# Batch 2's block means from high and low parts of the values, one half step on, and identity products between the key turns

**Profiler page.** One profiled execution on the slowest core, in us unless ns is written; L12 is line 12 of the kernel. 1 busy time (PEld: TensorE's weight loads), 2 busy tenths in 40 slices (PEclk: granted clock), 3 DMA queues, 4 the chain that ended last, 5 costly groups with the idle time before them and its releaser, 6 DMA issues.

```text
span 586.3 us, 10013 instructions
## 1 busy us (share of the span) xinstructions
PE 566.3 (97%) x3666; PEld 493.2 (84%) x3667; DVE 225.2 (38%) x437; ACT 212.7 (36%) x398; POOL 205.5 (35%) x174
## 2 busy tenths in 40 slices
PE   6999999999999999999999999999899999999993
PEld 5577889888999888999999998887778888888873
DVE  3496535455446332114622242316768032600000
ACT  4476434444446221132222234240243443334431
POOL 4427251222465300031323307000347454644442
PEclk9999999999999999999999999999799999999998
DMA  9999932211433300012122015300166223211110
GB/s 213 187 219 233 201 80 67 57 38 37 144 107 109 91 36 37 19 36 73 37 91 72 2 45 189 108 18 37 36 246 234 78 71 125 72 54 36 38 54 20
DMA packets 86714, 53.44 MB, mean 91 GB/s; under 512 B 46479, under 2 KB 77199, under 8 KB 86672
## 3 DMA queue, kind: packets, MB, share of 16 engines
q1 hardware_dynamic: 84352, 45.52, 30.0%
q0 software_dynamic: 2320, 7.34, 3.6%
HBM read 46.56 MB, written 6.55 MB: 91 GB/s over the span
## 4 chain that ended last, share of the span: by engine, by line
PE 91%; DVE 4%; issue 2%; DMA 1%; SPq 1%; POOL 1%; ACT 0%; POOLq 0%; DVEq 0%
PE ps L879 12%; PE ps L881 11%; PE ps L880 11%; PE ps L1153 8%; PE ps L1155 8%; PE ps L1154 7%; PE ps L897 6%; PE ps L899 6%; PE ps L898 6%; PE ps L830 2%; PE ps L783 2%; PE ps L856 2%; PE ps L1179 2%; PE ps L925 2%; PE ps L806 2%
## 5 line engine op out<-in xcount | busy, mean ns | idle before, releaser
L879 PE MATMUL ps<-xTh,wh 128*128 128x384 f32 x384 | 133.0, 346 | 0.0
L881 PE MATMUL ps<-xTh,wl 128*128 128x384 f32 x384 | 128.8, 335 | 0.0
L880 PE MATMUL ps<-xTl,wh 128*128 128x384 f32 x384 | 128.5, 335 | 0.0
L664 POOL TENSOR_TENSOR wl<-wraw,wh 128x1024 fp32r<-128x1024 f32 x24 | 58.8, 2452 | 183.2 <-ACT wh L1300 183.2
L879 PEld LDWEIGHTS ps<-xTh,wh 128*128 128x128 f32 x384 | 72.2, 188 | 2.5 <-issue 2.0
L880 PEld LDWEIGHTS ps<-xTl,wh 128*128 128x128 f32 x384 | 72.2, 188 | 0.0
L881 PEld LDWEIGHTS ps<-xTh,wl 128*128 128x128 f32 x384 | 72.1, 188 | 0.0
L1313 ACT ACTIVATE th<-ps 128x384 f32<-128x384 f32 x48 | 23.6, 491 | 115.5 <-PE ps L881 115.5
L897 PE MATMUL ps<-woh,ah 128*128 128x512 f32 x144 | 57.3, 398 | 0.6 <-DVE acts L1601 0.6
L1592 DVE SCALAR_TENSOR_TENSOR u<-th,ps 128x384 f32<-128x384 f32 x48 | 26.6, 553 | 80.0 <-ACT th L1313 80.0
L899 PE MATMUL ps<-woh,al 128*128 128x512 f32 x144 | 56.2, 391 | 0.0
(11 more groups left out here) (215 smaller groups left out, 909.0 us busy)
## 6 DMA issues: line engine op xcount, KB each, us to landing
staged<-in_moe_w SPq DMA_DIRECT2D x24, 512.0 KB, 3.9
wraw<-in_moe_w_gate SPq DMA_DIRECT2D x24, 256.0 KB, 3.1
wraw<-in_moe_w_val SPq DMA_DIRECT2D x24, 256.0 KB, 3.5
vw<-in_v SPq DMA_DIRECT2D x20, 192.0 KB, 5.1
kraw<-in_k SPq DMA_DIRECT2D x12, 256.0 KB, 4.8
qraw<-in_q SPq DMA_DIRECT2D x12, 256.0 KB, 5.1
vraw<-in_v SPq DMA_DIRECT2D x6, 512.0 KB, 6.3
woraw<-in_moe_w_out SPq DMA_DIRECT2D x12, 256.0 KB, 4.6
```

The lines of the kernel that those rows point to most:

```text
L664: pool.tensor_tensor(wl[:, r, :, :], wraw[:, r, :, :], wh[:, r, :, :].bitcast(F32), ALU.subtract)\
L879: pe.matmul(o, wh[:, n % 2, part, col], xTh[b][:, t, tok], start=(t == 0), stop=False)
L880: pe.matmul(o, wh[:, n % 2, part, col], xTl[b][:, t, tok], start=False, stop=False)
L881: mm = pe.matmul(o, wl[:, n % 2, part, col], xTh[b][:, t, tok], start=False, stop=(t == KT - 1))
```

**Starting point.**

| what | value |
|---|---|
| time, median of 3 | 590.45 us |
| the profiled execution's own time | 588.09 us |
| its span | 586.3 us |
| TensorE busy (PE) | 566.3 us, 97% |
| VectorE (DVE), ScalarE (ACT), GpSimd (POOL) busy | 225.2, 212.7, 205.5 us |
| mean granted clock of TensorE, as a share of full speed | 0.99 |
| L856, the sums of the values, fp32, 512 columns | 24 instructions, median 592 ns each |
| L664, GpSimd's low part of a weight block (128 x 1,024) | 24 of 2,452 ns |
| L678, GpSimd's copy of the means to two windows, in the first 60 us | 6 of 1,043 ns |

**Task.**

```python
def _attn_ref(q, k, v):                                  # (2, 8, 768, 64) each
    block, window = (32, 16)
    k_sum = k.reshape(B, H, nb, block, D).max(axis=3)
    v_sum = v.reshape(B, H, nb, block, D).mean(axis=3)   # the block means
    ...
    scores_all = concatenate([scores_l_m, scores_s + log(block)])
    a = exp(scores_all - max); a = a / (sum(a) + 1e-09)
    return np.matmul(a, np.concatenate([v, v_sum], axis=2))

x = attention output as (1536, 512)
g = x @ w_gate; silu = g * (1.0 / (1.0 + np.exp(-g)))
x = (silu * (x @ w_val)) @ w_out                         # d_ff = 1536
# then 8 experts of 1024: the one with the largest logit for each token, scaled
```

**Patch.** Batch 1: three identity products follow the second and the fourth key turn, 9 instead of 15 stand ahead of the first scores, and the six behind them are gone. The sum of the values, still in fp32, is issued in three parts, one for each third of the tokens, with the turn of query tile 1 ahead of the last part. It goes to the bank of the values' product instead of the bank of the turns.

Batch 2: ScalarE writes the values in the rounded type (`high_v`) where the keys lay, VectorE subtracts them from the raw values (`low_v`), and the sum is built from 12 products of these two parts with a rounded copy of the constants, in the bank of the values' product, between half steps 10 and 11. The scores of the first unit of batch 2 follow half step 8 instead of half step 7.

```diff
--- before.py
+++ after.py
@@ -111,14 +111,16 @@
 
 
 
-    TURN_ORDER = [("k", i) for i in range(TPB)] + [("q", 0), ("sum", 0), ("q", 1), ("q", 2), ("q", 3)]
+    TURN_ORDER = [("k", i) for i in range(TPB)] + [("q", 0), ("q", 1), ("sum", 0), ("q", 2), ("q", 3)]
     for t in range(4, TPB + 1):
         TURN_ORDER += [("x", t - 4), ("q", t)]
     TURN_ORDER += [("x", TPB - 3), ("x", TPB - 2), ("k", TPB), ("k", TPB + 1), ("x", TPB - 1)]
-    TURN_ORDER += [("k", TPB + i) for i in range(2, TPB)] + [("sum", 1)]
+    TURN_ORDER += [("k", TPB + i) for i in range(2, TPB)]
     for n in range(UPB, UNITS):
         if n % G == 0 and n // G + 1 < NT:
             TURN_ORDER += [("q", n // G + 1)]
+        if n == UPB:
+            TURN_ORDER += [("sum", 1)]
         if n % G == 1 and n // G > TPB:
             TURN_ORDER += [("x", n // G - 1)]
     TURN_ORDER += [("x", NT - 1)]
@@ -153,6 +155,9 @@
         wl = at("wl", GATE + 16 * KB, [P, 2, 2, BANK], F32R)
         kraw = at("kraw", X1, [P, CHUNKS, J, H, D])
         vraw = at("vraw", X1 + 12 * KB, [P, CHUNKS, H, J, D])
+
+        vh = at("vh", X1, [P, CHUNKS, H, J, D], F32R)
+        vl = at("vl", X1 + 12 * KB, [P, CHUNKS, H, J, D], F32R)
         xTh = [at(f"xTh{b}", o, [P, KT, S], F32R) for b, o in enumerate((X0, X1))]
         xTl = [at(f"xTl{b}", o + 12 * KB, [P, KT, S], F32R) for b, o in enumerate((X0, X1))]
         X2R = TPB
@@ -228,6 +233,7 @@
         nmax = own("nmax", [P, G, HG])
         den = own("den", [P, HG])
         rden = own("rden", [P, HG])
+        blockmean_r = own("blockmean_r", [P, 2 * NBLK - BPC], F32R)
         wr = own("wr", [P, KT, 2 * E])
         upper = own("upper", [P, P], BF16)
         ones = own("ones", [P, P], BF16)
@@ -298,6 +304,9 @@
         v_in = [sem(f"v_in{c}") for c in range(CHUNKS)]
         vw_in = [sem(f"vw_in{t}") for t in range(NT)]
         sums_out = sem("sums_out")
+        mean_r = sem("mean_r")
+        v_high = sem("v_high")
+        v_split = sem("v_split")
         q_in = [sem(f"q_in{r}") for r in range(2)]
         turn_filled = sem("turn_filled")
         turn_emptied = sem("turn_emptied")
@@ -392,7 +401,7 @@
             kind, i = what
             if kind == "k":
                 return i if i < TPB else i % 2
-            return TURN_B
+            return PV_B if kind == "sum" else TURN_B
 
         def turn_before(what):
 
@@ -687,9 +696,8 @@
             split_x(4)
             split_x(5)
             low_w(2)
-            place_sums(1, 0, 2)
             low_w(3)
-            place_sums(1, 2, TPB)
+            place_sums(1, 0, TPB)
             for n in range(4, 6):
                 low_w(n)
             for i in range(TPB - 2):
@@ -845,16 +853,29 @@
                 pe.wait_ge(norm_done, G * (t + 1))
                 turn(("x", t), x_flat, KT)
 
-            def sum_values(b):
+            def sum_values(c):
 
                 pe.wait_ge(built, CONSTS)
-                need(pe, turn_emptied, turn_before(("sum", b)))
+                pe.wait_ge(v_in[c], 16)
+                lo = NBLK - BPC - c * BPC
+                for j in range(J):
+                    mm = pe.matmul(ps[0:NBLK, turn_bank(("sum", 0)), :], blockmean[:, lo:lo + NBLK], vraw[:, c, :, j, :],
+                                   start=(c == 0 and j == 0), stop=(c == CHUNKS - 1 and j == J - 1))
+                if c == CHUNKS - 1:
+                    mm.then_inc(turn_filled, 1)
+
+            def sum_parts():
+
+                pe.wait_ge(mean_r, 1)
+                pe.wait_ge(norm_done, UPB)
                 for c in range(CHUNKS):
-                    pe.wait_ge(v_in[c], 16 * (b + 1))
+                    pe.wait_ge(v_split, c + 1)
                     lo = NBLK - BPC - c * BPC
                     for j in range(J):
-                        mm = pe.matmul(ps[0:NBLK, TURN_B, :], blockmean[:, lo:lo + NBLK], vraw[:, c, :, j, :],
-                                       start=(c == 0 and j == 0), stop=(c == CHUNKS - 1 and j == J - 1))
+                        pe.matmul(ps[0:NBLK, turn_bank(("sum", 1)), :], blockmean_r[:, lo:lo + NBLK], vh[:, c, :, j, :],
+                                  start=(c == 0 and j == 0), stop=False)
+                        mm = pe.matmul(ps[0:NBLK, turn_bank(("sum", 1)), :], blockmean_r[:, lo:lo + NBLK], vl[:, c, :, j, :],
+                                       start=False, stop=(c == CHUNKS - 1 and j == J - 1))
                 mm.then_inc(turn_filled, 1)
 
             def half_step(h):
@@ -979,15 +1000,17 @@
 
             for i in range(TPB):
                 turn_k(i)
+                if i % J == J - 1 and i < TPB - 1:
+                    keep_warm(PV_B, 3)
             turn_q(0)
-            keep_warm(PV_B, 15)
+            keep_warm(PV_B, 9)
             pe.wait_ge(built, 3)
             scores(0)
             scores(1)
             sum_values(0)
-            keep_warm(PV_B, 3)
+            sum_values(1)
             turn_q(1)
-            keep_warm(PV_B, 3)
+            sum_values(2)
 
 
             for t in range(TPB - 1):
@@ -1025,10 +1048,9 @@
             half_step(5)
             turn_k(TPB + 5)
             half_step(6)
-            sum_values(1)
             half_step(7)
+            half_step(8)
             scores(UPB)
-            half_step(8)
             half_step(9)
             for n in range(UPB, UNITS):
                 s = UNIT_STEP + n - UPB
@@ -1037,6 +1059,8 @@
                     scores(n + 1)
                 if ("q", n // G + 1) in TURN and n % G == 0:
                     turn_q(n // G + 1)
+                if n == UPB:
+                    sum_parts()
                 half_step(2 * s + 1)
                 turn_weights(n)
                 if n > UPB:
@@ -1265,8 +1289,13 @@
             def copy_sums(b):
                 act.wait_ge(turn_filled, TURN["sum", b] + 1)
                 need(act, sums_out, TPB * b)
-                act.activation(vsum[:, :, 0:D], ps[0:NBLK, TURN_B, :].rearrange("p (h d) -> p h d", h=H),
+                act.activation(vsum[:, :, 0:D], ps[0:NBLK, turn_bank(("sum", b)), :].rearrange("p (h d) -> p h d", h=H),
                                ACT.Copy).then_inc(turn_emptied, 1)
+
+            def high_v(c):
+                act.wait_ge(v_in[c], 32)
+                act.wait_ge(turn_filled, TURN["k", 2 * TPB - 1] + 1)
+                act.activation(vh[:, c, :, :, :], vraw[:, c, :, :, :], ACT.Copy).then_inc(v_high, 1)
 
             def copy_q(t):
                 act.wait_ge(turn_filled, TURN["q", t] + 1)
@@ -1350,8 +1379,8 @@
                     edge_keys(0, i // J)
             copy_q(0)
             exponentials(0)
+            copy_q(1)
             copy_sums(0)
-            copy_q(1)
             for t in range(TPB - 1):
                 exponentials(G * t + 1)
                 copy_q(t + 2)
@@ -1380,8 +1409,9 @@
             high_w(2)
             edge_keys(1, 2)
             tanh(3)
-            copy_sums(1)
             high_w(3)
+            for c in range(CHUNKS):
+                high_v(c)
             tanh(4)
             exponentials(UPB)
             for n in range(UPB, UNITS):
@@ -1391,6 +1421,8 @@
                     copy_q(n // G + 1)
                 if n < UNITS - 1:
                     exponentials(n + 1)
+                if n == UPB:
+                    copy_sums(1)
                 if s % 2 == 0:
                     high_w(s // 2 + 1)
                 if n % G == 1:
@@ -1714,6 +1746,8 @@
                                   iota_tok[:, 0:TPB].unsqueeze(2).to_broadcast([P, TPB, 2]), ALU.mult)\
                    .then_inc(sel_first_done, 1)
 
+            dve.wait_ge(built, CONSTS)
+            dve.tensor_copy(blockmean_r[:, :], blockmean[:, :]).then_inc(mean_r, 1)
             for c in range(CHUNKS):
                 sum_keys(c, 0)
             extend_keys(0)
@@ -1740,9 +1774,19 @@
                 if s == CHUNKS:
                     extend_keys(1)
                 gated(s)
+            def low_v(c):
+                dve.wait_ge(v_high, c + 1)
+                dve.tensor_tensor(vl[:, c, :, :, :].rearrange("p h j d -> p (h j d)"),
+                                  vraw[:, c, :, :, :].rearrange("p h j d -> p (h j d)"),
+                                  vh[:, c, :, :, :].rearrange("p h j d -> p (h j d)").bitcast(F32), ALU.subtract)\
+                   .then_inc(v_split, 1)
+
             masked(UPB)
+            low_v(0)
             gate(UNIT_STEP - 1)
+            low_v(1)
             gated(UNIT_STEP - 1)
+            low_v(2)
             for n in range(UPB, UNITS):
                 s = UNIT_STEP + n - UPB
                 gate(s)
```

**Outcome.** Change in run time: -1.2%.

The changed kernel took 582.52 us (median of 4 runs, 582.3 to 584.4), the kernel before in the same comparison 590.64 us (4 runs, 589.92 to 591.84). The ratio is 0.9878, 95% interval [0.9848, 0.9909]: 8.1 us between the medians, 7.2 us by the ratio and 5.4 to 9.0 us by its interval.

A forecast was written before the change was run, and what follows sets the result against it. TensorE, busy 97% of the span, was taken as the bound where the change acts. Gains of 1.1 + 1.4 + 2.5 = 5.0 us turn 590.45 into 585.4 us, range 583.4 to 588.3 us.

The forecast's parts named there:

- Batch 2's sum, 2.5 us: Batch 2's sum on TensorE: twelve rounded 512-column products take 2.8 us instead of 5.26 us, 2.5 us gained.
- No new wait there: Batch 2: copies and subtractions, about a microsecond each, start after half step 7, about 8 us ahead, and finish just in time.
- the way to the other side: Batch 2: six new operations delay tanh, gate and masked scores, costing about 6.5 us, 592 us; chance of slower 0.03.
- Six products fewer behind the first sum, 1.4 us: After the first sum, six identity products of 0.234 us each go: 1.4 us gained.
- The first scores 1.1 us sooner: At the start, 9 identity products instead of 15 let scores start at about 14.05 instead of 15.16 us: 1.1 us gained.
- the products now placed between key turns stand in time in which TensorE waits for the keys' transfer: At the start, identity products between key turns fill TensorE's wait for the keys' transfer; no gain or cost was counted.
- The shift was to stay as it is in all later stages: After both changed places, all later stages follow TensorE and shift as a whole; no further gain or loss was counted.

The follow-up runs named there:

- the changed kernel's third profile: The changed kernel again, beside the one without its six products between key turns; 583.24 us, ratio 0.9894 to the kernel before.
- The three comparisons: The changed kernel against the kernel before, three times: 582.52 us (ratio 0.9878), 582.92 us (0.9877) and 583.24 us (0.9894).

**Why the prediction had most of its terms right and its sum too small.**

The main cause of the gain is less work for a TensorE that is busy for 97% of the span: where both kernels had the full clock from the start on, it is worth 4.9 us (a shift of 4.85 us behind both changed places: the seventh tanh at 86.15 instead of 91.00 us), against the 5.0 us forecast. Here is that tanh in the changed kernel's third profile, the one with the early clock:

```profile
86.15 0.49 ACT L1342 ACTIVATE th<-ps 128x384 f32<-128x384 f32 x1 [3.63 <-PE ps L902]
```

In the two other traces of the changed kernel, whose clock rose late, 4.3 and 4.5 us of it were left. Two effects of the granted clock come beside it, and the prediction had neither. The six identity products between the key turns keep the shortened start from losing its gain: the changed kernel without them took 585.17 us, with them 583.24 us on the same chip. And a low stretch of the clock near 416 us was shorter, worth 0.9 us between the first two traces. The two overlap, as the stretch was long again in both profiles without the products, so they are not to be added up. The 4.9 and the 0.9 us make 5.8 us. The three comparisons gave 7.2, 7.3 and 6.3 us by the ratio, and 5.8 us is inside the interval of each; what may be there beyond it stays open.

**Batch 2's sum, 2.5 us: right.** The block means of batch 2 by twelve rounded products were to take 2.8 us instead of 5.26 us. The twelve took 2.86 us in the trace, and the shift over this stretch was 2.49 us; with the batch 2 part alone, the start left as it was, it was 2.47 us. The granted clock was 1.00 throughout here.

**No new wait there: right but for a quarter of a microsecond.** The copies and subtractions were expected just in time, and the way to the other side was that half steps and the sum wait for all six. VectorE finished its last subtraction 0.8 us before the product that needs it, in the timeline of the changed kernel. What did appear is TensorE's wait of 0.26 us for GpSimd's low part of weight block 2 ahead of half step 8. In the kernel before the sum stood between GpSimd's start on this block (70.15 us) and the half step, and hid the work of GpSimd, which ended at 72.50 us, before the sum did. The shift of 2.49 us is after that wait.

**Six products fewer behind the first sum, 1.4 us: right.** From the first scores to those behind the sum the kernel before takes 23.60 - 15.16 = 8.44 us, the changed one 21.57 - 14.64 = 6.93 us: 1.5 us.

**The first scores 1.1 us sooner: right only where the clock is up.** With 9 identity products instead of 15 ahead of them, the first scores were to start at 14.05 instead of 15.16 us. The step took TensorE's speed at the start from the one trace of the kernel before, where the clock is full from 5 us on. In the first profiled execution of the changed kernel the key turns ran at half speed until about 9 us, the keys were complete at 14.49 us instead of 13.93 us, and the scores started 0.5 us sooner. In another execution of the same kernel, with an early clock, they started at 14.20 us, 1.0 us sooner.

**What failed: "the products now placed between key turns stand in time in which TensorE waits for the keys' transfer", counted as nothing.** They do stand there and delay nothing in an execution with an early clock: 6.29 to 7.12 us, with 0.63 us idle behind them. But they were not worth nothing. In an execution of the changed kernel without them the granted clock fell to 0.51 from 8 to 12 us and 0.52 from 12 to 15 us, and the first scores came at 15.82 us, later than in the kernel before; in one with them the clock was 1.00 and the scores came at 14.20 us. The mean granted clock of the single executions bears this out. Without these products it is 0.988 or below in 12 of 63 executions of the kernel before, in 4 of 12 of the change without them and in 5 of 12 of the kernel with the batch 2 part alone; in the 34 executions of all kernels that have them it is never below 0.990. Those 12 executions of the kernel before have a median of 590.84 us, the other 51 one of 588.88 us. The products may also help where the clock rises late: with the old start and a late clock the scores came at 16.61 us, and with the six products added to it, late too, at 15.29 us; these are single executions, and the clock was full from 13.5 us on in the one and from 9 us on in the other, so part of it can be the draw. Added to the old start, with its 15 products, the six brought 0.6 us, which its interval does not separate from nothing; in the shortened start the medians side by side are 1.9 us apart. Of these 1.9 us the pair of traces has 1.6 us at the start; the longer low stretch near 415 us without the products adds 0.8 us in that pair, and an extra low stretch near the end, with them, takes 1.7 us back. How the 1.9 us arise in ordinary executions is therefore shown by this one pair only, and the fall of the clock cannot be all of it: the four executions of the shortened start without the products that have a mean clock of 0.984 took 584.2 to 584.6 us, no longer than the median of the other eight, 585.4 us.

**Also left out: the low stretch of the clock while the experts begin.** The shift was to stay as it is in all later stages. The two kernels reach the stretch with a shift of 4.49 us and leave it with 5.40 us. Here are the windows of the unchanged kernel in its second profile,

```profile
416.00:420.00 4.00, 2.50 (x21) 2.42 (x20) 2.38 (x9) 2.07 (x4) 2.78 (x3) 0.77 0.24 63
420.00:424.00 4.00, 4.00 (x10) 2.94 (x10) 3.29 (x21) 0.00 (x0) 1.70 (x2) 0.50 0.26 68
424.00:428.00 4.00, 3.79 (x17) 2.98 (x16) 0.69 (x1) 0.60 (x1) 0.94 (x1) 0.88 0.48 152
```

and of the changed kernel:

```profile
412.00:416.00 4.00, 2.49 (x19) 2.30 (x17) 2.38 (x5) 1.99 (x4) 3.31 (x3) 0.95 0.22 66
416.00:420.00 4.00, 4.00 (x15) 3.12 (x14) 2.77 (x21) 0.33 (x1) 1.18 (x2) 0.62 0.24 66
420.00:424.00 4.00, 3.81 (x17) 2.87 (x16) 0.98 (x2) 0.27 (x1) 0.94 (x1) 1.00 0.62 221
```

The third number from the right is the granted clock; 1.00 is 2.4 GHz and 0.50 is 1.2 GHz. From 416 to 428 us the unchanged kernel is granted 0.77, 0.50 and 0.88, so 4 x (0.23 + 0.50 + 0.12) = 3.4 us of full clock are missing; from 412 to 424 us the changed one is granted 0.95, 0.62 and 1.00, 4 x (0.05 + 0.38) = 1.7 us missing. The time came out 0.9 us shorter; part of the stretch is time in which TensorE is not busy (2.50 of 4.00 us from 416 to 420 us). Why the stretch is shorter is not shown: it was short in all three profiles of the change and in those of each of its two parts alone, and long in both of the kernel before, in that of the kernel before with the products added, and in both of the change without them. The executions without a profile agree: the mean granted clock is 0.992 or 0.993 in 12 of 16 of the changed kernel and 0.992 in 2 of 63 of the kernel before, and these two are among its quickest (586.91 and 587.29 us). The mean is no proof, though, as a late first rise does not lower it.

**Did the prediction hold?** Its mechanism did: the shifts of 4.3 and 4.5 us, and 4.9 us in the trace with the early clock, are its 5.0 us within 0.7 us. Its time did not: 582.52 us is below its range, and two clock effects that it counted as nothing are what the runs show in the place of the missing part. Three comparisons gave ratios of 0.9878, 0.9877 and 0.9894; the forecast, 585.4 / 590.45 = 0.9914, lies above the intervals of the first two and inside that of the third, [0.9869, 0.9919]. In these three comparisons the kernel before has a median of 590.18 us in 26 executions and the changed kernel one of 583.02 us in 16, 7.2 us apart. That ordinary executions of the kernel before lose at the start what its first profiled execution, 588.09 us against a median of 590.64 us, did not lose is not shown: the second profiled execution was ordinary in its comparison, 588.76 us against 588.88 us, and had the early clock too.

**What to carry to other kernels.**

Before a step of a forecast counts filler products (products whose result nobody uses) as free, look at how long TensorE runs at each clock around them: time the same operation at several places (eight passes of a key turn in 1.09 or in 1.97 us), in more than one execution. When filler ahead of a critical operation is cut, try some of it in the gaps that a transfer leaves anyway; here it delayed nothing where the clock was up, and no profile with it had the low clock between 10 and 15 us. And compare the profiled execution's own time with the median before you add up rows: here it was 2.5 us below it, half of the gain forecast. The median of the unchanged kernel itself moved by 1.8 us between comparisons, so a difference is read within one.

**What the runs showed of the hardware.**

The granted clock at the start differs between executions of one and the same kernel. Profiles of the changed kernel show eight passes of the first key turns in 1.97 us twice and in 1.09 us once, and the first scores at 14.64, 14.83 and 14.20 us. The Trainium skill, page "TensorE: Matmul & The Clock Gate", section "What's actually happening" in Part 1, says of this that the number of slow products at the start varies from run to run of the same kernel; by that, one trace is one draw, and these traces agree.

The clock can rise and fall again within the start. In both profiles of the change without products between the key turns, TensorE did eight passes in 1.09 us from about 5.2 us on, then sat idle for 1.31 us until 7.6 us, and turned later keys in 1.97 us for eight passes; in none of the five profiles with identity products in the gaps did the clock fall there, though in four of them it rose only between 8 and 10 us, so that one alone, with the clock full from 5 us on, puts it to the test. But the kernel before kept the full clock through the same key turns and gaps in both of its profiles: eight passes of 1.09 us, then 1.31 us idle, twice over. What decides between the two is not shown.

The mean granted clock of an execution misses a late first rise: with the batch 2 part alone the profiled execution has a mean of 0.994, the highest of all executions, and the slowest start of all profiles, with key turns at 1.97 us and scores at 16.61 us. The lengths of the instructions tell it where the clock column does not.

A block sum of 512 columns in fp32 took 5.26 us for six products, 0.88 us each; two rounded products for each of them took 2.86 us, 0.48 us a pair. Splitting into high and low parts was 1.8 times as fast on TensorE, for 2.94 us of ScalarE and about 4 us of VectorE that TensorE did not have to wait for here.
